# Query products on GpSimd, two key banks and undivided logarithms in a linear-attention and two-MLP kernel

## What was changed

Four things are changed together. The two halves of the keys are transposed into banks 1 and 7, with both key halves ahead of the queries; the attention's output then has bank 6 alone. The product of keys and values is made in three column tiles of 32 rows for each head, in place of one matmul of 96. The logarithm of the squared magnitude is no longer halved by an instruction of its own: the exponentials take half of it by their scale, and the small correction gets its factor from the bias of an exponential. The query products qe and qf are made by GpSimd.

```diff
+    KEYS = (1, 7)
 # GpSimd
+        nc.gpsimd.memset(ln_tiny[:, :], math.log(2e-6)).then_inc(consts, 1)
+        def q_side(n):
+            pool.wait_ge(exps, n + 1)
+            pool.wait_ge(qk_in[n % RING], ring_need(n, 32))
+            wait(pool, q_ready, n)
+            nc.gpsimd.tensor_tensor(qe[:, :], qs[:, n % RING, :], eq[:, n % 2, :], ALU.mult).then_inc(qchain, 1)
+            pool.wait_ge(trig, trig_need(n))
+            wait(pool, qT_ps, 2 * (n - 1))
+            pool.wait_ge(qchain, n + 1)
+            nc.gpsimd.tensor_tensor(qf[:, n % 2, :, :, :], both(qe[:, :]), turn_of(n), ALU.mult).then_inc(q_ready, 1)
+        for n in range(NT):
+            q_side(n)
 # ScalarE
         def magnitude_inverse(j):
             nc.scalar.activation(flat(sq_im[:, :, :]), flat(logd[:, j % LOGS, :, :]), ACT.Exp,
-                                 scale=-0.5).then_inc(inv_mag, 1)
+                                 scale=-0.5, bias=ln_tiny[:, 0:1]).then_inc(inv_mag, 1)
         def decays(n):
-            nc.scalar.activation(eq[:, n % 2, :], bank[0][:, 0:M], ACT.Exp)
-            nc.scalar.activation(ek[:, n % 2, :], bank[0][:, 0:M], ACT.Exp, scale=-1.0).then_inc(exps, 1)
+            nc.scalar.activation(eq[:, n % 2, :], bank[0][:, 0:M], ACT.Exp, scale=0.5)
+            nc.scalar.activation(ek[:, n % 2, :], bank[0][:, 0:M], ACT.Exp, scale=-0.5).then_inc(exps, 1)
         def copy_x(n):
-                           bank[6 + n % 2][:, 0:M]).then_inc(x_copied, 1)
+                           bank[6][:, 0:M]).then_inc(x_copied, 1)
         def step(n):
                 decays(n + 1)
+            copy_k(n, 1)
             copy_q(n, 0)
...
-            copy_k(n, 1)
             copy_q(n, 1)
 # VectorE
-        def half_log(j):
-            m = flat(logd[:, j % LOGS, :, :])
-            nc.vector.tensor_scalar(m, m, 0.5, LOG_CAP, ALU.mult, ALU.min).then_inc(log_half, 1)
         def whole_log(j):
-            nc.vector.scalar_tensor_tensor(out=m, in0=flat(sq_im[:, :, :]), scalar=-1e-6, in1=m,
-                                           op0=ALU.mult, op1=ALU.add).then_inc(log_ready, 1)
+            nc.vector.scalar_tensor_tensor(out=m, in0=m, scalar=2.0 * LOG_CAP, in1=flat(sq_im[:, :, :]),
+                                           op0=ALU.min, op1=ALU.subtract).then_inc(log_ready, 1)
         def step(n):
                 k_side(n + 1)
-                q_side(n + 1)
...
-                half_log(j + 2)
                 whole_log(j + 2)
 # TensorE
-        def turn(n, hf):
+        def turn_keys(n, hf):
             pe.wait_ge(k_ready, n + 1)
-            wait(pe, kT_copied[1 - hf], n + hf)
+            wait(pe, kT_copied[hf], n)
             for h in range(HH):
-                last = nc.tensor.transpose(bank[1][0:2 * D, h * P:(h + 1) * P],
+                last = nc.tensor.transpose(bank[KEYS[hf]][0:2 * D, h * P:(h + 1) * P],
...
+        def turn_queries(n, hf):
             pe.wait_ge(q_ready, n + 1)
             wait(pe, qT_copied, 2 * n + hf)
...
         def outer(n):
             for h in range(H):
-                last = mm(bank[5][0:2 * D, h * D:(h + 1) * D],
-                          kf[:, n % 2, h, :, :].rearrange("p s d -> p (s d)"),
-                          vs[:, n % RING, h, 0:D], start=True, stop=True)
+                for third in range(2 * D // QUARTER):
+                    rows = slice(third * QUARTER, (third + 1) * QUARTER)
+                    last = mm(bank[5][rows, h * D:(h + 1) * D],
+                              kf[:, n % 2, h, :, :].rearrange("p s d -> p (s d)")[:, rows],
+                              vs[:, n % RING, h, 0:D], start=True, stop=True,
+                              tile_position=(0, third * QUARTER))
         def output(n):
-            wait(pe, x_copied, n - 1)
+            wait(pe, x_copied, n)
...
         for n in range(NT):
-            turn(n, 0)
+            turn_keys(n, 0)
+            turn_keys(n, 1)
+            turn_queries(n, 0)
             if n % C < C - 1:
                 outer(n)
-            turn(n, 1)
             if n > 0:
                 output(n - 1)
+            turn_queries(n, 1)
```

More of the change, by code:

```diff
@@ L86, in build @@
     halfpi = place("halfpi", [P, 1])
+    ln_tiny = place("ln_tiny", [P, 1])
     slot_tok = place("slot_tok", [P, 2, NS])
@@ L283, in build @@
     mag_log = sem("mag_log")
-    log_half = sem("log_half")
     log_ready = sem("log_ready")
@@ L637, in _ @@
         nc.gpsimd.memset(state[:, :, :, D:WIDE], 0.0).then_inc(pads, 1)
-        pool.wait_ge(consts, 4)
+        pool.wait_ge(consts, 5)
         nc.gpsimd.affine_select(out=ident[:, :], in_=ident[:, :], compare_op=ALU.not_equal, fill=1.0,
@@ L782, in copy_k @@
             nc.scalar.copy(kT[:, hf * HH:(hf + 1) * HH, :],
-                           bank[1][0:2 * D, :].rearrange("p (h t) -> p h t", h=HH)).then_inc(kT_copied[hf], 1)
+                           bank[KEYS[hf]][0:2 * D, :].rearrange("p (h t) -> p h t", h=HH)).then_inc(kT_copied[hf], 1)
         def copy_x(n):
@@ L814, in _ @@
         act.preload_act_table_set("natural_log_exp_and_others")
-        act.wait_ge(consts, 7)
+        act.wait_ge(consts, 8)
         reciprocal_guess(0)
@@ L1129, in _ @@
     def _(dve):
-        dve.wait_ge(consts, 7)
+        dve.wait_ge(consts, 8)
         nc.vector.tensor_scalar(upto_turns[:, :], upto[:, :], 1.0 / TURN, None, ALU.mult).then_inc(consts_v, 1)
@@ L1160, in take_ratio, with whole_log @@
             nc.vector.tensor_tensor(x, x, flat(ar[:, j % 2, :, :]), ALU.mult).then_inc(ratio, 1)
-        def half_log(j):
+        def whole_log(j):
             dve.wait_ge(mag_log, j + 1)
@@ L1165, in half_log @@
             m = flat(logd[:, j % LOGS, :, :])
-            nc.vector.tensor_scalar(m, m, 0.5, LOG_CAP, ALU.mult, ALU.min).then_inc(log_half, 1)
-        def whole_log(j):
-            dve.wait_ge(log_half, j + 1)
-            m = flat(logd[:, j % LOGS, :, :])
-            nc.vector.scalar_tensor_tensor(out=m, in0=flat(sq_im[:, :, :]), scalar=-1e-6, in1=m,
-                                           op0=ALU.mult, op1=ALU.add).then_inc(log_ready, 1)
+            nc.vector.scalar_tensor_tensor(out=m, in0=m, scalar=2.0 * LOG_CAP, in1=flat(sq_im[:, :, :]),
+                                           op0=ALU.min, op1=ALU.subtract).then_inc(log_ready, 1)
         def wrap(n, src):
@@ L1188, in k_side @@
             nc.vector.tensor_tensor(kf[:, n % 2, :, :, :], both(ke[:, :]), turn_of(n), ALU.mult).then_inc(k_ready, 1)
[L1190 to L1199, removed]
         def copy_k(n, hf):
@@ L1259, in _ @@
         take_ratio(0)
-        half_log(0)
         whole_log(0)
@@ L1270, in _ @@
         k_side(0)
-        q_side(0)
-        half_log(1)
         whole_log(1)
@@ L1472, in _ @@
         mm = nc.tensor.matmul
-        pe.wait_ge(consts, 7)
+        pe.wait_ge(consts, 8)
         pe.wait_ge(consts_v, 1)
@@ L1544, in output @@
                         continue
-                    dst = bank[6 + n % 2][quarter * QUARTER:(quarter + 1) * QUARTER, kk * P:(kk + 1) * P]
+                    dst = bank[6][quarter * QUARTER:(quarter + 1) * QUARTER, kk * P:(kk + 1) * P]
                     weights, moving = (states, qT[:, n % 2, h, :]) if of_state else (values, aT[:, h, :])
```

## The program it belongs to

```python
mag = np.sqrt(a_re * a_re + a_im * a_im)
scale = np.minimum(mag, 0.999) / (mag + 1e-06)
a_re_n, a_im_n = (a_re * scale, a_im * scale)
for t in range(S):
    ar, ai = (a_re_n[:, :, t, :, None], a_im_n[:, :, t, :, None])
    new_re = ar * S_re - ai * S_im
    new_im = ar * S_im + ai * S_re
    kv = np.einsum('bhd,bhe->bhde', k[:, :, t], v[:, :, t])
    S_re, S_im = (new_re + kv, new_im)
    y[:, :, t] = np.einsum('bhd,bhde->bhe', q[:, :, t], S_re)
x = y.transpose(0, 2, 1, 3).reshape(B * S, H * D)
h = x @ moe_w_in
x = (h * np.cos(h)) @ moe_w_out
# per token: e = argmax(x @ w_gate);
# out = softmax(x @ w_gate)[e] * sigmoid(x @ w_output_gate)[e] * (relu(x @ w1[e]) @ w2[e])
```

## Baseline

| | before |
|---|---|
| median of 3 runs | 1077.37 us (1073.33 to 1077.44) |
| the profiled execution | 1077.06 us, span 1075.3 us |
| TensorE busy (PE) | 966.3 us, 90% |
| VectorE busy (DVE) | 567.5 us, 53% |
| ScalarE busy (ACT) | 564.2 us, 52% |
| GpSimd busy (POOL) | 257.2 us, 24% |

### Its profile

One profiled execution on the slowest core, in us unless ns is written; L12 is line 12 of the kernel. 1 busy time (PEld: TensorE's weight loads), 2 busy tenths in 40 slices (PEclk: granted clock), 3 DMA queues, 4 the chain that ended last, 5 costly groups with the idle time before them and its releaser, 6 DMA issues.

```text
span 1075.3 us, 21420 instructions
## 1 busy us (share of the span) xinstructions
PE 966.3 (90%) x6847; PEld 892.4 (83%) x6848; DVE 567.5 (53%) x977; ACT 564.2 (52%) x1037; POOL 257.2 (24%) x272
## 2 busy tenths in 40 slices
PE   0579999899699999999999999984599999999996
PEld 0267777788599999999999999984489998899985
DVE  4489999977485646564646464528122222222221
ACT  5567878765486757576767666640122222222221
POOL 0000000000045544443535353420122122221211
PEclk9889999999899999999999999985799999999999
DMA  9326666336247647373737373737777767871110
GB/s 179 55 49 110 112 107 110 66 67 164 103 149 235 231 144 245 128 250 123 256 117 256 117 256 123 242 130 228 247 249 242 257 200 253 252 242 32 38 38 2
DMA packets 209977, 172.18 MB, mean 160 GB/s; under 512 B 152583, under 2 KB 157762, under 8 KB 209536
## 3 DMA queue, kind: packets, MB, share of 16 engines
q1 hardware_dynamic: 202832, 160.01, 51.9%
q0 software_dynamic: 3968, 10.82, 3.1%
q10 hardware_dynamic: 3120, 0.59, 0.4%
HBM read 111.58 MB, written 61.18 MB: 161 GB/s over the span
## 4 chain that ended last, share of the span: by engine, by line
PE 77%; DVE 7%; DMA 6%; issue 5%; ACT 4%; DVEq 0%; ACTq 0%; SPq 0%; POOL 0%; POOLq 0%
PE bank L1581 19%; PE bank L1592 19%; PE bank L1721 12%; PE bank L1691 12%; DMA wexp<-expert_parts 4%; PE bank L1699 2%; PE bank L1547 2%; PE bank L1527 2%; PE bank L1611 1%; PE bank L1484 1%; PE bank L1500 1%; PE bank L1667 1%; PE bank L1485 1%; PE bank L1507 1%; PE bank L1517 1%
## 5 line engine op out<-in xcount | busy, mean ns | idle before, releaser
L1407 DVE SCALAR_TENSOR_TENSOR rr<-bank,rr 128x384 f32<-128x384 f32 x128 | 71.4, 557 | 136.2 <-ACT rr L924 136.1
L1581 PE MATMUL bank<-x_hi,win_lo 128*128 (+1 forms) x384 | 134.0, 349 | 4.8 <-DVE range L1393 4.8
L659 POOL TENSOR_TENSOR ew_lo<-ew_raw,ew_hi 128x512 fp32r<-128x512 f32 x96 | 128.6, 1340 | 14.9 <-issue 7.0
L1592 PE MATMUL bank<-wout_hi,g_lo 128*128 128x384 f32 x384 | 129.1, 336 | 2.3 <-DVE g_lo L1412 2.3
L991 ACT CAST hT_hi<-bank 128x512 fp32r<-128x512 f32 x62 | 33.3, 590 | 185.2 <-PE bank L1699 185.2
L1581 PE MATMUL bank<-x_hi,win_hi 128*128 (+1 forms) x384 | 130.3, 339 | 0.0
L1581 PE MATMUL bank<-x_lo,win_hi 128*128 (+1 forms) x384 | 130.0, 338 | 0.0
L1592 PE MATMUL bank<-wout_hi,g_hi 128*128 128x384 f32 x384 | 128.8, 335 | 0.0
L1592 PE MATMUL bank<-wout_lo,g_hi 128*128 128x384 f32 x384 | 128.4, 334 | 0.0
L1721 PE MATMUL bank<-wexp,hT_hi 128*128 x496 | 127.0, 337 | 0.0
L657 POOL CAST ew_hi<-ew_raw 128x512 fp32r<-128x512 f32 x96 | 62.0, 646 | 264.5 <-DMA ew_raw<-in_moe_w 264.5
(11 more groups left out here) (193 smaller groups left out, 1980.8 us busy)
## 6 DMA issues: line engine op xcount, KB each, us to landing
wexp<-expert_parts SPq DMA_DIRECT2D x96, 512.0 KB, 4.7
ew_raw<-in_moe_w SPq DMA_DIRECT2D x96, 256.0 KB, 3.0
expert_parts<-ew_hi SPq DMA_DIRECT2D x96, 256.0 KB, 2.1
expert_parts<-ew_lo SPq DMA_DIRECT2D x96, 256.0 KB, 2.5
ar<-in_a_re SPq DMA_DIRECT2D x24, 192.0 KB, 4.6
qs<-in_q SPq DMA_DIRECT2D x24, 192.0 KB, 2.9
ks<-in_k SPq DMA_DIRECT2D x24, 192.0 KB, 3.5
vs<-in_v SPq DMA_DIRECT2D x24, 192.0 KB, 2.9
```

Of the source, the lines that this page charges most:

```text
L659: nc.gpsimd.tensor_tensor(ew_lo[:, i % PB, :], ew_raw[:, i % PB, :], ew_hi.bitcast(F32)[:, i % PB, :], ALU.subtract).then_inc(piece_split, 1)
L1407: nc.vector.scalar_tensor_tensor(out=r, in0=bank[f % HB][:, 0:GT], scalar=TURN, in1=r, op0=ALU.mult, op1=ALU.mult).then_inc(g_full, 1)
L1581: last = mm(bank[f % HB][:, 0:GT], w[:, kk, f * P:(f + 1) * P], x[:, bass.ds(g * G, G), kk, :], start=(m == 0), stop=(m == len(parts) - 1))
L1592: last = mm(bank[4 + t][:, 0:M], a[:, f % 2, t * P:(t + 1) * P], w[f // FQ][:, f % FQ, :], start=(f == 0 and m == 0), stop=(f == FC - 1 an ...
```

## Measured

New time over old: 0.9916, so faster.

The changed kernel takes 1067.44 us (median of 5 runs, 1066.43 to 1068.80) against 1077.37 us (5 runs): a ratio of 0.9916, 95% interval 0.9893 to 0.9938, so 9.9 us faster. Its profiled execution, the slowest of the five, has a span of 1066.6 us, against 1075.3.

A forecast was written before the change was run, and what follows sets the result against it. VectorE was taken to set the pace of the attention stage; 4.5 us on VectorE, 2 us before the first tile and 2 us of key-bank waits made 8.5 us: 1069 us, range 1055 to 1085.

The forecast's parts named there:

- What GpSimd gives back: Attention tiles: half of GpSimd's 3.0 us, 1.5 us a tile, returns as waiting in VectorE instructions with two SBUF inputs.
- VectorE sets the pace: First stage, 24 attention tiles: VectorE, busy 19.07 and 18.50 us of 20, bounds it; TensorE could go about a tenth faster.
- What the interference cost: Attention tiles: 1.5 us a tile of VectorE waiting beside GpSimd, charged in full against the 1.76 us removed.
- The net gain on VectorE: Some 18 attention tiles that carry decay work: 1.76 less 1.5, about 0.25 us each, 4.5 us in all.
- The start: Before the first attention tile: 2 us saved, with a halved logarithm, qe and qf off VectorE's list.
- The key bank: Key transposes in the attention stage: a second bank takes a short wait off TensorE, 2 us in all.
- The column tiles: Key-value products on TensorE in the attention stage: more but shorter matmuls, put at nothing.

## Looking back

### Why the prediction was right, and where its sum was not

The change gained 9.9 us, from 1077.4 to 1067.4, where 8.5 us and 1069 were forecast. The gain came from TensorE's side and from a shift of addresses, and not from the unloading of VectorE: between the first output copy and the last TensorE's busy time fell from 190.2 to 181.8 us, and its idle time rose from 19.0 to 23.4. With the second key bank and its order undone the kernel was 4.1 us slower; with the column tiles undone, 3.4 us slower; 32 bytes of unused space alone made the kernel before 3.1 us faster; and the query products on GpSimd cost 2.9 us, since putting them back on VectorE brought 1064.55 us. That makes 4.1 + 3.4 + 3.1 - 2.9 = 7.7 us of the 9.9. These are differences of medians, each good to about 2 us. The 2.2 us left are for the undivided logarithms, for what the parts do together and for noise; the logarithms were not tried by themselves.

Step by step:

- **What GpSimd gives back.** The prediction took 1.51 us of query products a tile off VectorE and let 1.5 us return, because VectorE's instructions with two SBUF inputs wait for GpSimd. This was right: with that move alone about 1.3 us a tile came back as longer instructions on VectorE, and the kernel before took 1077.41 us with it and 1076.92 without, ratio 1.0002 (0.9990 to 1.0014). In the changed kernel `ke` rose from 549 to 1231 ns and `kf` from 959 to 1367 on average, 1.1 us a tile. The Trainium skill, "SBUF — State Buffer", "Who interferes with whom", says that a VectorE instruction with two SBUF inputs and a GpSimd instruction that reads SBUF hold each other off for whole instructions. The traces agree from both sides: a `ke` of 0.55 us ran to 2.06 us, ending 0.41 us after a GpSimd product, and GpSimd multiplications of 8 columns took up to 1.7 us with a minimum of 0.2.
- **VectorE sets the pace.** This is the step that failed. It was read from two stretches in which VectorE was busy 19.07 and 18.50 us of 20 in the kernel before, and from VectorE work of 9.5 us a tile, which no row shows. From the first output copy to the last of that kernel TensorE was the busier, 190.2 us of 209.2 against VectorE's 177.7 (7.7 us a tile). In the changed order a tile took 8.64 us with the queries wholly on VectorE and 8.61 us with nearly all of them left out, though VectorE was busy 28.6 us less over 23 tiles. Most of the query work that was moved lay in slack there. Whether it did in the old order too was not tried without GpSimd's interference.
- **What the interference cost.** The prediction charged it as waiting that passes through to the end. In the traces it did not: TensorE sat idle for 23.4 us over 23 tiles with the queries on GpSimd and for 23.7 us with them back on VectorE. The tile took 8.92 us in place of 8.64 because the same 3062 matmuls kept TensorE busy for 181.8 us in place of 175.0: with the queries on GpSimd its granted clock fell to 0.50, 1.2 GHz, in four stretches of 3.4 us, which cost up to 6.8 us (an estimate, half of 13.7), and with them on VectorE it stayed at 1.00. These two traces are the slowest and the fastest of their kernels; the medians lie 2.9 us apart, and the mean granted clock was 0.958 to 0.962 in all executions of the one and 0.963 to 0.966 in all of the other. Why it falls in the one and not in the other stays open: in the kernel before with the query products alone moved to GpSimd it stayed at 1.00 from 71 to 275 us.
- **The net gain on VectorE**, 0.25 us on 18 tiles, 4.5 us, came from the halved logarithm alone, since the queries came out even. Of the measured gain 2.2 us are left for it, its noise included.
- **The start**, 2 us before the first tile, was put at too much: the first output copy came at 73.8 us, 74.5 before, 0.7 us.
- **The key bank**, put at 2 us, is worth 4.1. It removed the waits of the key transposes on VectorE's copies, 6.4 us between 70 and 250 us, and added 7.1 us of waits of the sums on the wrapped phases, since ScalarE now gets the second half of the queries after the output; undone, the first came back with 6.9 us and the second fell by 4.7. These sums nearly cancel, so they do not explain the 4.1 us, which rest on the medians.
- **The column tiles**, put at nothing, are worth 3.4 us. They cut the key-value products' busy time from 25.1 us (266 matmuls, 16 a tile) to 14.5 us (768, 48 a tile) between 70 and 250 us. The Trainium skill, "TensorEngine Tiling (Array Packing)", "Key Properties", says that different tiles can load weights and multiply in parallel; that agrees with 48 matmuls of 0.21 us each finished in 0.81 us, where the 16 wide ones, of 0.25 us each, took 1.33.
- **The placement** was not in the sum. The new bias of one word moves every tile behind it by 32 bytes. The MLP took 414.6 and 414.8 us in the two kernels whose tiles had not moved, and 412.8 and 413.0 with the unused word alone and with the whole change; the experts 288.3 and 288.2 against 286.5 and 286.5. That is 1.8 and 1.8 us for the word alone, of which its trace keeps 1.9 by the end, since the time between the two stages grew from 63.3 to 65.0 us; the median of the whole kernel gained 3.1.

So the total was near by luck, because errors met: VectorE's part and the start were put too high, the key bank and the column tiles too low, and the placement, which was not in the sum, made up what GpSimd cost.

### What to carry to other kernels

Before moving elementwise work to GpSimd, count the VectorE instructions with two SBUF inputs that will run beside it, and ask if the work to be moved is on the path at all: a VectorE that is 95% busy in two stretches of 20 us need not set the pace of the stage. Before a difference between two traces is put down to waits, compare TensorE's busy and idle time over the same matmuls, and its granted clock. Where a change adds or removes a tile, compare the stages that it doesn't touch; if they move, run the old kernel with the same shift before crediting the change. Parts that are bundled are worth undoing one by one: the kernel without the part that sounded most like an offload was the fastest of those that compute everything.

### What the runs showed of the hardware

One unused word ahead of the other tiles shifted their SBUF addresses by 32 bytes, and the MLP got 1.8 us (414.6 to 412.8) and the experts 1.8 us (288.3 to 286.5) shorter, with the same instructions; the whole kernel 0.27%, interval 0.12% to 0.42%. The median of the experts' second-layer matmuls went from 337 to 334 ns. Which operand's address matters was not tried.

The granted clock can fall in one kernel and not in another after the same wait. In the changed kernel and in the one with the queries back on VectorE, TensorE waited 1.67 us for a wrap and started the next sum at 85.5 us; in the first the clock fell to 0.50 at 86.4 us for 3.4 us, in the second it stayed at 1.00.

A GpSimd multiplication of 8 columns took 0.2 us at least, and 0.92 us when VectorE's `kf` had started 0.09 us ahead of it; so a short GpSimd instruction is held off as well as a long one. GpSimd's products of 384 and 768 values took 0.997 and 1.82 us at their shortest.
